# Three-stage attention, slot MoE and SoLU: 64x32 score tiles, three rounds interleaved, ten weight places, three tiles turned on TensorE

## The chip, the cores and the metric

The kernel runs on one core of one Trainium2 chip. The metric is the device time of the whole launch in microseconds (us). TensorE is called PE, VectorE DVE, ScalarE ACT, GpSimd POOL, and the queue from which all transfers are issued SP.

## What is computed

Three stages follow each other. The attention has 8 batches, 8 heads, 576 tokens and 64 values per head, with 32 "packs" per head:

```python
def sm_attn(qq, kk, vv):
    s = scale * np.matmul(qq, kk.transpose(0, 1, 3, 2))
    a = softmax(s)
    return np.matmul(a, vv)
p_packed = sm_attn(p, k, v)
out = sm_attn(q, p_packed, p_packed)
```

Its output, as x of 4608 tokens x 512, goes into a soft mixture with 32 slots, 8 experts and 1024 hidden values:

```python
logits = x @ phi
d = softmax(logits, axis=0);  c = softmax(logits, axis=1)
slot_input = d.T @ x
h = relu(slot_input[e] @ w1[e]);  slot_out[e] = h @ w2[e]
x = c @ slot_out
```

Last comes a SoLU block on 4608 tokens: `h = x @ w_in`, `solu = h * softmax(h)`, a layer norm with gain g_ln, and `ln @ w_out`. Inputs and outputs are float32.

## The kernel before

**Attention.** The work goes in four rounds of two batches (1152 tokens, nine row tiles of 128). Round i has a packing part A (pack scores against k, softmax, transposition, sums with v) and a query part B (scores of q against the packed keys, softmax, transposition, logits, the two softmaxes over slots, sums for the slots). In `full_round` part A of round i lies beside part B of round i-1, in an order written out by hand for each engine (PE from L597, ACT from L850, DVE from L1092); every engine works strictly in that order. Rounds 1 and 2 are one loop body, round 0, round 3 and the last part B are copies of it.

`scores_a` (L423, matmuls at L434) multiplies p against k. For it `pack_blocks` (L979, operations at L984 and L985) sets two heads of p in a block-diagonal 128x64 operand, so that a matmul uses 128 rows of the array and 64 columns. Four calls make a round. DVE takes the maximum (L990), ACT the exponential (L811), DVE scales the 576 columns (L999), PE transposes (L445), ACT copies (L840), and `packed` (L459) multiplies with v. `blocks_b` and `keep_pp` on ACT put the packed rows in blocks and keep a copy, `turn_pp` transposes them.

`scores_b` (L485, matmuls at L500) keeps 128 tokens of q as the operand that is loaded and streams 64 columns of the block-diagonal `ppT` past them. It gives scores with tokens on partitions: twelve matmuls for each third of a round, and sixteen where a tile lies across both batches. DVE takes maxima (L1020) and subtracts (L1021), ACT takes the exponential (L817), DVE sums (L1029 to L1031), POOL multiplies (L364), PE transposes (L510). `logits` (L524) to `slot_inputs` (L584) then make the slot sums one after the other, each with a DVE or ACT step between. `split_c` on DVE (L1071, L1072) splits the combine weights in two halves; `transpose_c` (L576) turns them, and ACT copies them to `cT`.

**Weights.** w1 and w2 are 16 pieces of 2 MB. There are eight places for them (W_PLACE), some of which are the buffers of the attention. SP issues all transfers in order. The first eight pieces are loaded as places come free, w_in (2 MB in one transfer) follows after the slots' transposition (L695), and each of the last eight pieces waits for the piece in its place to be used (`w_used`).

**Slots.** PE multiplies pieces 0 to 7 (L707) and, behind a relu, transpositions and copies, pieces 8 to 15 (L751); `turn_o` (L724) and `add_g` (L734) gather the product with w_in in two banks, from which ACT and DVE make `gmat`.

**Tiles.** 36 tiles of 128 tokens follow. `hidden` (L767) is the product c x gmat; DVE takes the maximum (L1206), ACT the exponential (L928), DVE the product (L1215). `turn_blocks` (L1224) transposes 32x32 blocks, `spill` (L307) writes them to DRAM and `regroup` (L315) reads them back regrouped, so that tokens lie along the free axis. ACT makes the high half (`high`, L921), DVE the low half (`low`, L1229), and `project` multiplies with w_out in 24 matmuls (L778, L779, L782). `hidden` runs three tiles ahead (AHEAD).

Of the kernel before, what the change touches and what calls it, by code (L numbers as in the profile page):

```python
# [11 lines left out]
P = 128  # L28
# [8 lines left out]
HALF = P // 2  # L37
TILES = B * SEQ // P
# [3 lines left out]
G4 = 4  # L42
TINY = 1e-9
# [4 lines left out]
def build(nc, q, k, v, p, phi, w1, w2, w_in, w_out, g_ln, u_dram, out):  # L48
    ctx = ExitStack()
    with ctx:  # L50
# [9 lines left out]
        arena_at = nc.sbuf_base  # L60
        arena = sb("arena", [P, 4, RT * 2 * P])
        packT_e = arena[:, 0, :].rearrange("p (g t) -> p g t", g=2)
        packs_tok = arena[:, 1, :].rearrange("p (t c) -> p t c", t=RT)
        attn = arena[:, 2, :].rearrange("p (t c) -> p t c", t=RT)
        attnT = arena[:, 3, :].rearrange("p (g t) -> p g t", g=2)
        wo_hi = over("wo_hi", [P, FC, DM], F32R, arena_at)

        kbuf = sb("kbuf", [P, PAIRS * TOK])
        vbuf = sb("vbuf", [P, RT * DM])
        qbuf = sb("qbuf", [P, PAIRS * TOK])  # L70
        slots_at = nc.sbuf_base
        wslots = sb("wslots", [P, 4, 4096])
        w_in_sb = sb("w_in_sb", [P, KC, FF])
        wo_lo = over("wo_lo", [P, FC, DM], F32R, slots_at + 3 * 16384)

        u_hi = [over(f"u_hi{s}", [P, FC, P], F32R, arena_at + 16384 + s * 4096) for s in range(2)]
        u_lo = [over(f"u_lo{s}", [P, FC, P], F32R, arena_at + 24576 + s * 4096) for s in range(2)]
        gmat = over("gmat", [P, FF], F32R, slots_at + 16384)
        c_cur = [over(f"c_cur{s}", [P, P], F32R, slots_at + 20480 + s * 512) for s in range(2)]

        e_sb = [kbuf[:, s * FF:(s + 1) * FF] for s in range(2)]
        u_sb = [vbuf[:, s * FF:(s + 1) * FF] for s in range(2)]
        sq_sb = vbuf[:, 2 * FF:3 * FF]
        y_sb = [qbuf[:, s * DM:(s + 1) * DM] for s in range(2)]
        u_blk = [qbuf[:, (s + 1) * FF:(s + 2) * FF] for s in range(2)]
        u_ff = [kbuf[:, 2 * FF:3 * FF], kbuf[:, 3 * FF:4 * FF], vbuf[:, 3 * FF:4 * FF]]
        GB = P // 32
        BLK = FF // GB
        AHEAD = 3
        CYCLE = 6  # L90

        p_raw = sb("p_raw", [P, 2 * PAIRS, PACKS])

        p_blk = w_in_sb[:, 0, 0:DM].rearrange("p (a c) -> p a c", c=2 * PACKS)
        ppT = sb("ppT", [P, 2 * PAIRS, 2 * PACKS])
        pp = w_in_sb[:, 0, DM:].rearrange("p (a c) -> p a c", c=P)
        pp_keep = w_in_sb[:, 3, 0:DM].rearrange("p (a c) -> p a c", c=P)
        c_cat = sb("c_cat", [P, RT, P])
        phi_sb = sb("phi_sb", [P, PAIRS, SLOTS])
        pphi = sb("pphi", [P, 4, SLOTS])  # L100
        small = sb("small", [P, FC * P])
        logit, c_sb, d_sb = (small[:, n * RT * SLOTS:(n + 1) * RT * SLOTS].rearrange("p (t s) -> p t s", t=RT)
                             for n in range(3))
        uT = small[:, 3 * RT * SLOTS:3 * RT * SLOTS + P].rearrange("p (a s) -> p a s", a=4)
        acc = w_in_sb[0:SLOTS, 1, 0:DM].rearrange("p (g x c) -> p g x c", g=2, x=2)
        cmax = sb("cmax", [P, SLOTS])
        mb = w_in_sb[0:SLOTS, 1, DM:DM + P]
        lT = w_in_sb[0:3 * SLOTS, 2, 0:3 * P]
        u_part = w_in_sb[:, 2, 3 * P:5 * P]
# [1180 lines left out]
```

## Time and profile before

| what | value |
|---|---|
| time, median of 3 runs | 476.15 us (475.29 to 477.13) |
| span of the profiled execution | 479.2 us |
| PE busy | 412.4 us, 86% of the span |
| DVE busy | 297.0 us, 62% |
| ACT busy | 221.0 us, 46% |
| POOL busy | 97.0 us, 20% |
| DMA | 114.24 MB, mean 238 GB/s |

Shares are of the whole span, over stages with different limits, and so the stages are read one by one. A group of matmuls can be several instructions running side by side in different parts of the array; its length is then shorter than the number times the mean. One float32 matmul appears as two instructions; a float32 transposition as one.

### The profile page before, as it was taken

How to read it: one execution, taken by the hardware profiler on the slowest of the kernel's cores; microseconds unless marked ns; L12 is line 12 of the kernel's file. 1: busy time of each engine (PE TensorE's matmuls, PEld its weight loads, DVE VectorE, ACT ScalarE, POOL GpSimd, SP SyncE). 2: the span in 40 equal slices, each digit the busy share in tenths (PEclk: the TensorE clock that was granted, in tenths of full speed). 3: DMA queues.
4: the chain of work that ended last, by engine and by line, in shares of the span. 5: the costliest groups of instructions: out<-in, count | busy, mean ns of one | idle time of the engine just before them, and what ended most of it. 6: DMA issues, size and time to landing. Idle time of an engine off the chain costs nothing.

```text
span 479.2 us, 9111 instructions
## 1 busy us (share of the span) xinstructions
PE 412.4 (86%) x3296; PEld 309.1 (64%) x3296; DVE 297.0 (62%) x421; ACT 221.0 (46%) x366; POOL 97.0 (20%) x316
## 2 busy tenths in 40 slices
PE   3679889898688778977742999999999999999997
PEld 1457657656566634354420888888888888888885
DVE  2539576746834725340047688888888888888851
ACT  1423542543432321040025566676676766666651
POOL 0006201200210210000014133333333333333310
PEclk9986599699978978989895899999999999999999
DMA  8998940933399606999604765676666666666651
GB/s 309 374 425 315 361 167 32 340 122 131 105 426 429 252 41 201 417 429 429 282 0 165 200 209 197 223 238 222 230 226 218 221 219 219 222 228 220 240 202 49
DMA packets 39964, 114.24 MB, mean 238 GB/s; under 512 B 4224, under 2 KB 23296, under 8 KB 36608
## 3 DMA queue, kind: packets, MB, share of 16 engines
q1 hardware_dynamic: 39936, 113.86, 64.0%
q8 instruction: 19, 0.31, 0.3%
q14 instruction: 9, 0.07, 0.0%
HBM read 85.53 MB, written 28.31 MB: 238 GB/s over the span
## 4 chain that ended last, share of the span: by engine, by line
PE 51%; issue 32%; DMA 8%; POOL 4%; DVE 2%; ACT 1%; SPq 1%; POOLq 0%
PE ps L778 14%; PE ps L779 14%; PE ps L782 14%; DMA arena<-w 6%; POOL arena L364 4%; PE ps L767 3%; PE ps L707 3%; DMA gl<-g_ln 2%; PE ps L751 1%; PE ps L734 1%; DMA kbuf<-u_dram 1%; DVE qbuf L1224 1%; DVE vbuf L1215 1%; ACT kbuf L928 1%; DVE st L1206 0%
## 5 line engine op out<-in xcount | busy, mean ns | idle before, releaser
L778 PE MATMUL ps<-wo_hi,u_hi 128*128 128x512 f32 x288 | 113.3, 393 | 3.8 <-ACT u_hi L921 3.8
L779 PE MATMUL ps<-wo_lo,u_hi 128*128 128x512 f32 x288 | 113.0, 392 | 0.0
L782 PE MATMUL ps<-wo_hi,u_lo 128*128 128x512 f32 x288 | 71.1, 389 | 0.0
L778 PEld LDWEIGHTS ps<-wo_hi,u_hi 128*128 128x128 f32 x288 | 54.7, 190 | 15.9 <-ACT u_hi L921 4.5
L1206 DVE TENSOR_REDUCE st<-ps 128x1 f32<-128x1024 f32 x36 | 44.0, 1221 | 30.3 <-PE ps L767 30.3
L779 PEld LDWEIGHTS ps<-wo_lo,u_hi 128*128 128x128 f32 x288 | 54.7, 190 | 11.4
L782 PEld LDWEIGHTS ps<-wo_hi,u_lo 128*128 128x128 f32 x288 | 54.1, 188 | 11.2
L928 ACT ACTIVATE kbuf<-ps,st 128x1024 f32<-128x1024 f32 x36 | 40.2, 1116 | 35.9 <-DVE st L1206 35.9
L934 ACT ACTIVATE vbuf<-vbuf,st 128x1024 f32<-128x1024 f32 x36 | 41.5, 1153 | 25.3 <-POOL st L394 25.3
L1215 DVE SCALAR_TENSOR_TENSOR vbuf<-ps,kbuf 128x1024 f32<-128x1024 f32 x36 | 44.1, 1224 | 9.0 <-ACT kbuf L928 5.6
L1224 DVE STREAM_TRANSPOSE qbuf<-vbuf 128x1024 f32<-128x1024 f32 x36 | 44.8, 1245 | 2.9 <-DVE vbuf L1215 0.2
L500 PE MATMUL ps<-ppT,qbuf 128*128 128x64 f32 (+1 forms) x320 | 39.3, 293 | 6.4 <-DVE arena L1021 4.6
L500 PEld LDWEIGHTS ps<-ppT,qbuf 128*128 128x128 f32 (+1 forms) x320 | 37.0, 204 | 9.6 <-DVE arena L1021 5.7
L942 ACT ACTIVATE qbuf<-ps,st 128x512 f32<-128x512 f32 x36 | 24.8, 690 | 18.6 <-PE ps L782 18.3
L767 PE MATMUL ps<-gmat,c_cur 128*128 128x512 f32 x72 | 23.3, 409 | 11.5 <-POOL c_cur L382 10.1
L364 POOL TENSOR_TENSOR arena<-arena,ssum 128x768 f32<-128x768 f32 x12 | 17.7, 1479 | 74.0 <-DVE ssum L1031 74.0
L434 PE MATMUL ps<-kbuf,w_in_sb 128*64 128x288 f32 x128 | 23.4, 488 | 9.5 <-DMA kbuf<-k 7.5
L817 ACT ACTIVATE arena<-arena 128x768 f32<-128x768 f32 x12 | 10.1, 843 | 45.2 <-DVE arena L1021 45.2
L1229 DVE TENSOR_TENSOR u_lo<-kbuf,u_hi 128x1024 fp32r<-128x1024 f32 x24 | 29.1, 1214 | 1.9 <-ACT u_hi L921 1.9
L394 POOL TENSOR_TENSOR st<-st,consts 128x1 f32<-128x1 f32 x36 | 6.8, 190 | 107.7 <-DVE vbuf L1215 107.7
L921 ACT ACTIVATE u_hi<-kbuf 128x1024 fp32r<-128x1024 f32 x24 | 25.2, 1051 | 3.5 <-DMA kbuf<-u_dram 3.5
L767 PEld LDWEIGHTS ps<-gmat,c_cur 128*128 128x128 f32 x72 | 13.7, 194 | 16.0 <-POOL c_cur L382 11.2
(147 smaller groups left out, 553.6 us busy)
## 6 DMA issues: line engine op xcount, KB each, us to landing
u_dram<-qbuf SPq DMA_DIRECT2D x36, 512.0 KB, 2.7
wslots<-w SPq DMA_DIRECT2D x7, 2048.0 KB, 17.5
kbuf<-u_dram SPq DMA_DIRECT2D x96, 128.0 KB, 2.7
kbuf<-k SPq DMA_DIRECT2D x8, 1152.0 KB, 7.2
vbuf<-v SPq DMA_DIRECT2D x4, 2304.0 KB, 10.7
qbuf<-q SPq DMA_DIRECT2D x4, 2304.0 KB, 9.4
out<-qbuf SPq DMA_DIRECT2D x36, 256.0 KB, 2.3
arena<-w SPq DMA_DIRECT2D x3, 2048.0 KB, 16.5
```

The source lines that it names most:

```text
L364: nc.gpsimd.tensor_tensor(a3, a3, ssum[:, r, :].unsqueeze(2).to_broadcast([P, 3 * HEADS, PACKS]), ALU.mult).then_inc(attn_ready, 1)
L500: last = nc.tensor.matmul(ps[r0:r0 + rows, bank + c // 512, c % 512 + a * 64:c % 512 + a * 64 + 64], q_t[:, a, t * P + r0:t * P + r0 + row ...
L767: last = nc.tensor.matmul(ps[:, 2 * (x % 3) + f, :], c_cur[x % 2][:, :], gmat[:, f * 512:(f + 1) * 512], start=True, stop=True)
L778: nc.tensor.matmul(ps[:, bank, :], u_hi[buf][:, fc, :], wo_hi[:, fc, :], start=fc == 0, stop=False)
L779: nc.tensor.matmul(ps[:, bank, :], u_hi[buf][:, fc, :], wo_lo[:, fc, :], start=False, stop=False)
L782: last = nc.tensor.matmul(ps[:, bank, :], u_lo[buf][:, fc, :], wo_hi[:, fc, :], start=False, stop=fc == FC - 1)
L928: nc.scalar.activation(e_sb[x % 2], ps[:, b:b + 2, :].rearrange("p a b -> p (a b)"), ACT.Exp, bias=st[:, x % CYCLE, 0:1], accum_out=st[:, ...
L934: nc.scalar.activation(sq_sb, u_sb[x % 2], ACT.Square, bias=st[:, x % CYCLE, 4:5], accum_out=st[:, x % CYCLE, 3:4]).then_inc(sq_ready, 1)
L1206: nc.vector.tensor_reduce(st[:, x % CYCLE, 0:1], ps[:, b:b + 2, :], AX.XY, ALU.max, negate=True)\
L1215: nc.vector.scalar_tensor_tensor(u_sb[x % 2], ps[:, b:b + 2, :].rearrange("p a b -> p (a b)"), 1.0, e_sb[x % 2], ALU.mult, ALU.mult, accum ...
L1224: nc.vector.transpose(u_blk[x % 2], u_sb[x % 2]).then_inc(blk_ready, 1)
L1229: nc.vector.tensor_tensor(by_chunk[0], u_ff[x % 3].rearrange("p (j q r) -> p q j r", j=GB, q=FC), by_chunk[1].bitcast(F32), ALU.subtract). ...
```

## The change

- Scores use the array in tiles of 64 rows and 32 columns, one head per tile, four heads in the columns and two in the rows; the row halves write to different banks. `pack_scores` needs no block-diagonal operand. `query_scores` loads the packed keys and streams 288 tokens of q; its scores come out with packs on partitions, are copied to `eT` by ACT (one half) and DVE (the other), and `turn_scores` transposes them with 18 transpositions a round.
- The packing softmax isn't scaled over its 576 columns; `normal_pp` scales the 128 packed columns of each batch after the product with v.
- A round has three parts instead of two: packing of round j+1 (a), query softmax of round j (b), and slots of round j-1 (c). They stand in one order per engine, with six passes (j from -1 to 4) written out without a loop. Four PSUM places (Q0, Q1, T0, T1) are shared, each with a semaphore of its own.
- The split of the combine weights moves from DVE to POOL; the scaling of w_out on POOL is cut into eight pieces, spread behind rounds 0, 1 and 2. The sum of d comes from a column of ones beside `attn`, without matmuls of its own.
- There are ten weight places. Pieces 0 to 9 are loaded before the slots' stage; piece 10 waits for `w_used` 1, pieces 11 to 15 and w_in (in four transfers) for `w_used` 7.
- The first three tiles are transposed by PE from `u_sb` into PSUM, and `high` and `low` read them from there; no spill and no regroup for these.

```diff
-                for n in range(2):
-                    for j in range(2):
-                        last = nc.tensor.matmul(ps[64 * j:64 * j + 64, s1_bank(i, u) + n, 0:SEQ // 2], p_blk[:, b * 4 + 2 * g + j, :],
-                                                k_t[:, 2 * g + j, 2 * b + n, :], start=True, stop=True)
+            def pack_scores(i, b):
+                pe.wait_ge(k_in[b], 16 * (i + 1))
+                pe.wait_ge(ps_ready, i + 1)
+                for g in range(2):
+                    fill(f"Q{g}", ("E", i, b, g))
+                for n in range(2):
+                    for x in range(PAIRS):
+                        for g in range(2):
+                            last = nc.tensor.matmul(ps[32 * x:32 * x + 32, 2 * g + n, 0:NH],
+                                                    p_raw[HALF * g:HALF * g + HALF, 4 * b + x, :],
+                                                    k_t[HALF * g:HALF * g + HALF, x, b * SEQ + n * NH:b * SEQ + (n + 1) * NH],
+                                                    start=True, stop=True)
...
+            def query_scores(j, b, n):
+                pe.wait_ge(q_in[b], 16 * (j + 1))
+                pe.wait_ge(tr_out[b], number["ppT", j, b])
+                fill(f"Q{n}", ("S", j, b, n))
+                c = b * SEQ + n * NH
+                for x in range(PAIRS):
+                    for g in range(2):
+                        last = nc.tensor.matmul(ps[32 * x:32 * x + 32, 2 * n + g, 0:NH],
+                                                ppT[HALF * g:HALF * g + HALF, b, 32 * x:32 * x + 32],
+                                                q_t[HALF * g:HALF * g + HALF, x, c:c + NH], start=True, stop=True)
+                last.then_inc(s2t_done, 1)
...
+            def turn_scores(j, r):
+                pe.wait_ge(q_out[1 if r != 1 else 0], number["S", j, min(r, 1), 1 if r != 1 else 0])
+                pe.wait_ge(q_out[0], number["S", j, min(r, 1), 0])
+                wait(pe, s_sub, 3 * j + r)
+                for t in range(3):
+                    c = (3 * r + t) * P
+                    for g in range(2):
+                        last = nc.tensor.transpose(s2[:, (2 * t + g) * P:(2 * t + g + 1) * P], eT[:, g, c:c + P], ident[:, :])
...
+            load_packs(0)
+            load_k(0, 0)
+            load_k(0, 1)
+            load_v(0)
+            load_q(0, 0)
+            load_q(0, 1)
...
+            load_packs(1)
+            load_k(1, 0)
+            load_k(1, 1)
+            sp.dma_start(wslots[:, 3, :], w_out).then_inc(w_out_in, 16)
+            load_v(1)
+            load_weights(0)
+            load_q(1, 0)
+            load_q(1, 1)
...
+            sp.wait_ge(gu_done, ROUNDS)
+            load_weights(9)
+            sp.wait_ge(w_used, 1)
+            load_weights(10)
+            sp.wait_ge(w_used, 7)
+            load_w_in(0)
+            load_weights(11)
+            load_weights(12)
+            load_w_in(1)
+            load_weights(13)
+            load_weights(14)
+            load_w_in(2)
+            load_weights(15)
+            load_w_in(3)
...
+            for x in range(TURNED):
+                turn_tile(x)
+                project_hi(0, x)
+                hidden(0, x + AHEAD)
+                project_lo(0, x)
...
+            for j in range(ROUNDS + 1):
+                if j < ROUNDS:
+                    normalise_b(j, 0)
+                    normalise_b(j, 1)
+                if j > 0:
+                    combine(j - 1)
+                if j < ROUNDS:
+                    normalise_b(j, 2)
+                if j < 3:
+                    scale_w_out(*((0, 3), (3, 3), (6, 2))[j])
...
+                if isinstance(m, int) and tile(m, x) < TURNED:
+                    act.wait_ge(ut_psum, x + 1)
+                    wait(act, o_psum, x - 1)
+                    nc.scalar.activation(u_hi[x % 2][:, :, :].rearrange("p q s -> p (q s)"),
+                                         ps[:, 2 * x:2 * x + 2, :].rearrange("p a b -> p (a b)"), ACT.Copy)\
+                      .then_inc(hi_ready, 1)
```

The order on PE for one pass is, with the parts' letters: query scores of the first batch (b), transposition of the second batch's packed rows (b), last third of attention (c), score transpositions and phi (b), query scores of the second batch (b), logits (c), pack scores of the first batch (a), score transpositions (b), logits turned (c), first third of attention (b), pack scores of the second batch and packs turned (a), score transpositions (b), maxima (c), first batch packed (a), slot sums (c), second third of attention (b), packed rows turned (a), slots and combine weights (c), and the second batch packed (a).

## Rows read from the trace of the kernel before

**Rows 1.** Windows: length, busy us of each engine (instructions), granted clock, DMA share, GB/s
```profile
74.46:113.14 38.68, 34.16 (x418) 25.54 (x416) 26.14 (x55) 16.08 (x35) 5.11 (x4) 0.87 0.49 183
...
189.84:206.26 16.42, 15.17 (x136) 4.81 (x136) 5.54 (x2) 1.02 (x1) 0.00 (x0) 1.00 0.98 393
...
246.13:263.62 17.49, 3.64 (x8) 1.67 (x9) 12.00 (x14) 8.44 (x14) 5.67 (x24) 0.62 0.33 114
...
289.20:476.00 186.80, 186.79 (x825) 154.34 (x823) 143.75 (x148) 122.29 (x179) 55.77 (x233) 1.00 0.63 214
```

**Rows 2.** Chain that ended last, in order of time: start, length, what
```profile
189.88 7.12 PE ps L707 x64
...
206.26 26.82 DMA arena<-w
233.22 3.57 PE ps L751 x64
...
239.52 1.93 PE ps L751 x64
...
246.13 0.75 PE ps L767 x2
...
263.62 0.80 PE ps L778
...
282.87 0.45 PE ps L767 x2
...
476.03 0.69 ACT qbuf L942
```

**Rows 3.** Timeline of PE in the attention: start, length, operation, [idle before]
```profile
7.45 5.18 PE L434 MATMUL ps<-kbuf,w_in_sb 128*64 128x288 f32 x24 [7.45 <-DMA kbuf<-k]
...
22.80 1.73 PE L459 MATMUL ps<-vbuf,arena 128*32 128x64 f32 x80
...
73.47 1.06 PE L584 MATMUL ps<-w_in_sb,small 64*32 64x128 f32 x16
74.46 2.89 PE L500 MATMUL ps<-ppT,qbuf 128*128 128x64 f32 x24
77.29 1.19 PE L434 MATMUL ps<-kbuf,w_in_sb 128*64 128x288 f32 x8
...
83.20 0.87 PE L445 MATMUL ps<-ident,arena 128*128 128x128 f32 x6
85.54 4.63 PE L500 MATMUL ps<-ppT,qbuf 128*128 128x64 f32 x24 [1.46 <-DVE arena L1021]
...
98.43 1.49 PE L524 MATMUL ps<-arena,pphi 128*32 128x384 f32 x15
...
162.13 1.08 PE L593 MATMUL ps<-wslots,ones 128*128 128x512 f32 x2
...
172.14 2.78 PE L524 MATMUL ps<-arena,pphi 128*32 128x384 f32 x16 [0.67 <-ACT arena L847]
```

**Rows 4.** Groups of DVE by line and form, 0 to 250 us: busy, mean ns
```profile
L999 DVE TENSOR_SCALAR arena<-arena,esum 128x576 f32<-128x576 f32 x16 | 14.9, 931 | 0.6
L990 DVE TENSOR_REDUCE nmax<-ps 128x1 f32<-128x576 f32 x16 | 12.0, 748 | 15.1 <-PE ps L434 15.1
...
L1072 DVE TENSOR_TENSOR c_cat<-small,c_cat 128x576 fp32r<-128x576 f32 x4 | 3.0, 758 | 0.1
```

**Rows 5.** Timeline of POOL and DVE in one round
```profile
81.83 1.48 POOL L364 TENSOR_TENSOR arena<-arena,ssum 128x768 f32<-128x768 f32 x1 [12.54 <-DVE ssum L1031]
82.01 1.62 DVE L999 TENSOR_SCALAR arena<-arena,esum 128x576 f32<-128x576 f32 x1
...
105.88 0.52 DVE L999 TENSOR_SCALAR arena<-arena,esum 128x576 f32<-128x576 f32 x1
```

**Rows 6.** The page's rate of all transfers in 40 equal slices of the span
```profile
GB/s 309 374 425 315 361 167 32 340 122 131 105 426 429 252 41 201 417 429 429 282 0 165 200 209 197 223 238 222 230 226 218 221 219 219 222 228 220 240 202 49
```

**Rows 7.** The page's group of the high half of a tile: busy, mean ns, idle before
```profile
L921 ACT ACTIVATE u_hi<-kbuf 128x1024 fp32r<-128x1024 f32 x24 | 25.2, 1051 | 3.5 <-DMA kbuf<-u_dram 3.5
```

More of the change, by code:

```diff
@@ L42 @@
 G4 = 4
+PLACE = 4096
+PITCH = 260
+TURNED = 3
+AHEAD = 3
+CYCLE = 6
 TINY = 1e-9
@@ L79, in build @@
[L79 to L87, printed above, removed]
@@ L101, in build @@
[L101 to L108, printed above, removed]
@@ L110, in build @@
+        lT = mix[0:3 * SLOTS, 2304:2688]
+        mb = mix[0:SLOTS, 2688:2816]
+        u_part = mix[:, 2816:3072]
+        pphi = [mix[:, 3072 + 128 * n:3200 + 128 * n].rearrange("p (g b s) -> p g b s", g=2, b=2) for n in range(2)]
         ident = sb("ident", [P, P])
         ones = sb("ones", [P, P])
+        same = sb("same", [P, 4, SLOTS])
+        uT = sb("uT", [P, 4, SLOTS])
+        acc = sb("acc", [P, P])
+        cmax = sb("cmax", [P, SLOTS])
+        cmax4 = sb("cmax4", [P, 4, SLOTS])
@@ new lines, in build, with place_at @@
+        h_sb = mix[:, 1280:2304]
+        slot_outT = mix[:, 2304:2816].rearrange("p (k r s) -> p k r s", k=KC, r=4)
+        o_sb = [region[:, 6 * PLACE + 256 * n:6 * PLACE + 256 * (n + 1)] for n in range(2)]
+        def place_at(n):
+            return slots_at + n * PLACE * 4 if n < 3 else region_at + (n - 3) * PLACE * 4
+        wo_lo = over("wo_lo", [P, FC, DM], F32R, slots_at + 3 * PLACE * 4)
+        wo_hi = over("wo_hi", [P, FC, DM], F32R, place_at(6))
+        gmat = over("gmat", [P, FF], F32R, place_at(7))
@@ L167, in build @@
+        blk_out = [sem(f"blk_out{n}") for n in range(2)]
+        uff_in = [sem(f"uff_in{n}") for n in range(3)]
         block = ctx.enter_context(nc.Block())
@@ new lines, in combine @@
+            def combine(n):
+                pool.wait_ge(c_sum, n + 1)
+                nc.gpsimd.tensor_tensor(c_sb, c_sb, rsum[:, :].unsqueeze(2).to_broadcast([P, RT, SLOTS]), ALU.mult)\
+                  .then_inc(pool_step, 1)
+                pool.wait_ge(pool_step, 2 * n + 1)
+                wait(pool, tc_done, 3 * n)
+                twice = c_sb.unsqueeze(2).to_broadcast([P, RT, 2, SLOTS])
+                high, low = (c_cat[:, :, :].rearrange("p t (a n s) -> p t a n s", a=2, n=2)[:, :, :, x, :] for x in range(2))
+                nc.gpsimd.tensor_copy(high.bitcast(F32R), twice).then_inc(pool_step, 1)
+                pool.wait_ge(pool_step, 2 * n + 2)
+                nc.gpsimd.tensor_tensor(low.bitcast(F32R), twice, high, ALU.subtract).then_inc(cc_ready, 1)
@@ L902, in _ @@
+            for j in range(-1, ROUNDS + 1):
+                one_round(j)
             for gg in range(2):
@@ L943, in scaled_out @@
                   .then_inc(y_ready, 1)
-            for x in range(AHEAD):
-                exp_h(0, x)
-                square(0, x)
+            exp_h(0, 0)
+            exp_h(0, 1)
             high(0, 0)
+            square(0, 0)
+            exp_h(0, 2)
+            square(0, 1)
+            high(0, 1)
+            square(0, 2)
             for x in range(CYCLE):
```

1484 lines of the change are left out of this document (756 added, 728 removed).

## The prediction

> **What bounds the kernel now.** I read the windows by stage first, then the chain that ended last, then PE's timeline, because the shares of the whole span mix three stages.
>
> From 289 to 476 us PE is busy for all of 186.8 us at full clock [rows 1]. The change leaves the work of these tiles as it is. So what can be won lies before about 283 us, where the fourth tile's projection begins, right behind the `hidden` at 282.87; from there to the last copy at 476.03 there are 192.7 us [rows 2], and the span ends 3.2 us later.
>
> The attention ends at 189.9, where the slots' matmuls begin [rows 2]. A full round takes 38.68 us; PE is busy for 34.16 of them, DVE for 26.14, and the granted clock is 0.87 of full [rows 1]. So PE is nearly the bound, with 4.5 us of waiting between. The transfers aren't: 183 GB/s in that round against 425 to 429 where they run full [rows 1, 6].
>
> The slots' stage runs from 189.88 to 246.13, 56.2 us [rows 2]. Transfers run at 393 GB/s at its start [rows 1], and one wait on the chain ends with a weight piece at 233.22. From `hidden` at 246.13 to the fourth tile's projection there are 37.2 us, of which the first 17.5 are the way of the first tile through DRAM, with PE busy for 3.64 only [rows 1, 2].
>
> **Scores.** A call of `scores_a` is 8 instructions in 1.19 us, two column halves side by side [rows 3]: four steps of 0.24 and 0.23 of filling. In the new form 16 instructions of the same 288 columns fill eight tiles. If all eight run side by side that is two steps, 0.48 + 0.23 = 0.7 us; if only the four column tiles do, it is 1.2. Below 0.5 it can't well come, since 80 small instructions took 1.73, 22 ns each [rows 3]. I take 0.7, for `slot_inputs` already sets two row halves writing to different banks side by side: 16 instructions of 128 columns (0.107 each by the same scale) take 1.06 and not 1.9 [rows 3]. Packing scores go from 4 x 1.19 = 4.8 to 2 x 1.2 = 2.4 a round. Query scores go from about 8.5 (three groups like the 2.89 one) to 4 x 0.7 = 2.8, plus 18 transpositions at 0.87 for six [rows 3], 2.6. With 0.7 for the sums of ones, PE saves 2.4 + 3.1 + 0.7 = 6.2 a round, and 1.7 more where a query group ran at half clock (4.63 against 2.89). 34.16 becomes 26 to 27.
>
> **DVE.** Out go four scalings of 576 columns (0.93 each) and the split of the combine weights (2 x 0.76) [rows 4], with the block building 5.8 in all. In come two copies of 576 columns from PSUM, 0.75 each by the maximum over as many [rows 4], and small scalings, 0.9 together. 26.14 becomes about 22.5, and 24 with the gaps between some fifty operations. The split costs POOL about 2 x 1.1 us by its 1.48 for 768 columns [rows 5]; only `turn_c`, late in the pass, waits for it. If it came late it would cost up to 2.2 a pass.
>
> **Interleaving.** I laid the three queues side by side for a full pass with these durations at full clock. PE waits 1.0 us for the first third of the softmax (subtraction, exponential, sums, POOL's 1.48), 0.6 for the second exponential of the packing, about 0.5 at the combine weights; the last of the pass comes at 26.8. Two things lengthen it. While POOL multiplied, a DVE scaling took 1.62 instead of 0.52 [rows 5]; in the new order the `inverse_a` of the second batch falls into POOL's third multiplication, +1.2 at most. And a clock of 0.87 stays likely, since short waits stay: it costs PE some 3 us, part of which falls into waits. I take 30.5 a full pass, between 26.8 (neither) and 35 (below).
>
> The passes: packing alone ends at 21.5 (before, the same point was 22.80 + 1.73 = 24.5 [rows 3]; the scaling between exponential and transposition, and half the scores, are gone). Pass 0 has no slot work. That is some 7 us of PE: 14.7 from the logits at 98.43 to the next round at 113.14, less 2.6 of packing, 2.4 of scores, 0.7 of turning and 2 of waits [rows 3]; 23 us are left, to 44.5. Then q of round 1 must be there: SP has queued 18.7 MB up to it, the half that is needed first 17.5. At 309 and 374 GB/s for the first two slices and 425 behind [rows 6] that is about 46.5 with landing. So pass 1 starts there, not earlier. Passes 1 and 2 take 61, to 107.5; their transfers, 9.3 MB each, take 22 us of 30 and are hidden. If a pass got below 27, they wouldn't be. Pass 3 has no packing (9 less) but the eight column sums at 0.9 each (two instructions in 1.08 with overlap [rows 3]): 26.5, to 134. Pass 4 is the slot work alone, a chain of small steps: before, 172.14 to 189.88 [rows 2, 3]; 17 us, to 151. That is 39 earlier.
>
> **Ten places.** The slots' PE work is the same. Pieces 0 to 9 are there by then. A new wait stands on SP: `w_used` 7, with all of pieces 11 to 15 and w_in queued behind it. It is raised some 14.6 us into the stage (7.12 a four pieces, relu and turning between [rows 2]); behind it 12 MB have to come in before piece 15's matmuls, 5 x 2.1 + 3 x 0.5: 30 us at 425 GB/s with landing. Piece 15 starts at 44.8 and 6.6 lie behind it (239.52 to 246.13 [rows 2]), so the stage takes 52 instead of 56.2. If PE's cold start behind a wait (3.57 for 64 against 1.93 [rows 2]) falls on the last piece, 2 to 4 more. `hidden` starts at 203.5.
>
> **Turned tiles.** Spill, regroup and the 32x32 transposition of the first tile go: behind maximum, exponential and product come eight transpositions, about 1.1 by six in 0.87 [rows 3], and `high`, 1.05 [rows 7]. With 0.75 for `hidden` [rows 2] and three steps of DVE and ACT over 1024 columns at about 1.2, the first projection starts 6.6 after `hidden` instead of 17.5. Given back: the projection of each of the next two tiles waits for its turning and `high`, 2.2 each; the start at half clock stays; and the fourth tile, whose `hidden` now follows the first projection, still goes through DRAM, 17.5 and a turn in DVE's order. It is ready at about 31 after `hidden`, 6 less than the 37.2 of before. So the fourth tile's projection starts at 234.5.
>
> **Sum.** 234.5 + 192.7 + 3.2 = 430.4 as a profiled span, against 479.2. The median of the runs lies 3 us under the span, so I forecast 427.
>
> **Rivals.**
> *The copies set the pace.* Scores now leave PSUM twice, and DVE has some fifty steps in a fixed order among three rounds. If it stays at the share it had, 26.14 of 38.68, its 24 us make passes of 35. Then passes 0 to 3 are about 3, 4.5, 4.5 and 3 longer: 442. For it speaks that PE and DVE now have nearly equal work; against it that only 2 us of waits came out of the queues. The Trainium skill, "TensorEngine Tiling (Array Packing)", Performance Considerations, says that tiling speeds up TensorE but not the emptying of PSUM, which may become the bottleneck; no row here shows by how much, and it would stand for this rival.
> *Row tiles don't run side by side.* 0.5 more for each of eight calls, 4 a full pass, some 13 in all: 440. Or the change doesn't speed up scores at all, and the rest stands.
> *No half clock and no hold by POOL.* Passes of 27, then paced by transfers: about 414.
> *Slower than before.* The fixed orders lock: PE waits for DVE of one round while DVE waits for PE of another, and their work adds instead of overlapping, 26 + 22 = 48 a full pass. Then the attention ends near 213 and the time is 489. It decides from 43 a full pass on, 12.5 more in each of four. Against it: in no place of the queues as I laid them does either wait over 1.5 us.
>
> **Chances.** Forecast, 414 to 436: 0.56. Copies or rows of tiles: 0.26, to 450. Under 414: 0.10. Above 450 and still faster: 0.04. Slower or the same: 0.04. The range 412 to 450 leaves out under 2 in 10 and takes in 440 and 442. A measurement of this kernel can tell about 0.5% from no change; faster by more than that 0.95, same 0.01, slower 0.04.
>
> **What would show it.** A full pass (from one first query score to the next) of 30; sixteen score instructions in 0.7; no PE wait over 1.5 in it. The first slot matmul near 151, `hidden` near 203, a wait for the last pieces in the slots' stage. The first projection 6.6 after `hidden`. The tiles behind as long as before. I am wrong if a score group takes 1.2, if DVE's maxima wait for nothing and PE waits for DVE, or if the fourth tile's projection waits long for its regroup.

## The result and the profile after

The changed kernel takes 439.48 us (median of 4 runs, 436.23 to 441.21) against 476.31 for the kernel before (475.29 to 477.13): a ratio of 0.920, 95% interval 0.914 to 0.926. The forecast was 427. The range 412 to 450 holds the time; the likeliest case's own range, 414 to 436, misses it by 3.5.

Four lines of the page of after: the span, the busy time of the engines, the instruction queue (packets, MB, share), and the chain that ended last by engine.

```profile
span 438.2 us, 9488 instructions
PE 372.2 (85%) x3503; PEld 270.6 (62%) x3503; DVE 273.4 (62%) x396; ACT 216.1 (49%) x354; POOL 107.6 (25%) x331
...
q8 instruction: 24, 0.39, 0.4%
...
PE 66%; DVE 13%; DMA 11%; issue 4%; ACT 4%; SPq 1%; POOL 0%; DVEq 0%; ACTq 0%
```

"issue" has 4% of the chain, 17 us over all engines: time in which the engine waited for nothing that the profile shows. My sum had no term for it. Next the windows of after, cut where a pass, the slots' stage, the head of the tiles and the rest begin (columns as in [rows 1]):

```profile
24.68:49.21 24.53, 16.96 (x375) 10.67 (x374) 16.42 (x32) 11.27 (x23) 5.28 (x4) 0.99 1.02 411
49.21:77.22 28.01, 24.56 (x466) 15.63 (x465) 21.30 (x49) 14.83 (x32) 10.17 (x10) 0.95 1.03 409
77.22:109.26 32.04, 24.53 (x469) 15.24 (x465) 22.79 (x49) 14.68 (x32) 11.34 (x11) 0.95 0.91 360
109.26:133.10 23.84, 20.72 (x244) 11.49 (x240) 17.42 (x38) 8.32 (x17) 7.18 (x6) 1.00 0.86 328
133.10:152.65 19.55, 11.59 (x97) 7.11 (x97) 6.65 (x23) 4.96 (x12) 2.73 (x3) 0.74 0.37 137
152.65:206.76 54.11, 41.45 (x681) 23.27 (x681) 13.71 (x10) 8.28 (x9) 0.52 (x2) 1.00 0.69 274
206.76:241.93 35.17, 26.53 (x110) 20.59 (x111) 20.09 (x22) 18.08 (x28) 9.43 (x40) 0.90 0.22 73
241.93:438.20 196.27, 193.09 (x850) 159.40 (x850) 149.91 (x156) 128.54 (x188) 60.08 (x246) 1.00 0.62 212
```

A full round of 38.68 us [rows 1] became passes of 28.0 and 32.0. Both hold the same 24.5 us of PE work, so the 4.0 us between them are waits. By place: the attention ends 37.2 us earlier (152.65 against 189.88 [rows 2]), the slots' stage is 2.1 shorter, the head of the tiles (from the first `hidden` to the fourth tile's projection) 2.0 shorter, the tiles behind are 0.4 longer. That is the 41.0 us between the spans, 479.2 and 438.2. The medians lie only 36.8 apart: the profiled execution of before was longer than the timed ones, and nothing shows in which stage, so each of these differences can be too large by up to some 4 us.

PE's timeline of after, the score groups and all waits for issue (start, length, operation, idle before):

```profile
24.23 0.69 PE L267 MATMUL ps<-region 128*32 128x64 f32 x22 [1.10 <-issue]
...
27.91 0.81 PE L289 MATMUL ps<-region,mix 64*32 64x288 f32 x16
...
31.04 0.68 PE L289 MATMUL ps<-region,mix 64*32 64x288 f32 x5 [1.27 <-issue]
...
48.58 0.94 PE L267 MATMUL ps<-region 128*32 128x64 f32 x23 [1.41 <-issue]
...
57.64 1.20 PE L240 MATMUL ps<-region,mix 64*32 64x288 f32 x32
...
79.83 2.17 PE L289 MATMUL ps<-region,mix 64*32 64x288 f32 x29 [1.94 <-issue]
...
88.43 1.20 PE L240 MATMUL ps<-region,mix 64*32 64x288 f32 x32 [1.18 <-issue]
...
104.85 0.31 PE L267 MATMUL ps<-region 64*32 64x64 f32 x6 [0.34 <-issue]
...
179.29 0.64 PE L550 MATMUL ps<-wslots,c_cat 128*32 128x128 f32 x14 [1.56 <-issue]
...
187.42 0.85 PE L550 MATMUL ps<-wslots,c_cat 128*32 128x128 f32 x21 [1.52 <-issue]
```

Two readings. Sixteen score instructions take 0.8, thirty-two 1.20: the eight tiles run side by side, as assumed. And eight waits for issue make 10.3 us; the kernel before had three, 2.7 us in all. All but one fall in the middle of a group: 14 products of w2 wait, although 50 of the same piece with the same operands had just run. Not all of them are on the chain that ended last. It has four, 5.5 us. The one at 48.58 lies beside a transfer of p that the chain follows instead, and the two in the slots' stage lie beside the last weight pieces:

```profile
38.78 13.22 DMA mix<-p
```

### The profile page after: what moved, and what is told of

It reads as the page before. It is cut to its first block, busy times and chain, and to the rows that moved or that the text cites. A ratio compares the mean times of both kernels' runs of the same rounds, so it can differ in the third digit from the quotient of the medians.

```text
span 438.2 us, 9488 instructions
## 1 busy us (share of the span) xinstructions
PE 372.2 (85%) x3503; PEld 270.6 (62%) x3503; DVE 273.4 (62%) x396; ACT 216.1 (49%) x354; POOL 107.6 (25%) x331
## 4 chain that ended last, share of the span: by engine, by line
PE 66%; DVE 13%; DMA 11%; issue 4%; ACT 4%; SPq 1%; POOL 0%; DVEq 0%; ACTq 0%
PE ps L587 15%; PE ps L588 15%; PE ps L594 14%; DMA region<-w 7%; PE ps L571 3%; DMA mix<-p 3%; PE ps L511 3%; PE ps L289 2%; PE ps L240 2%; PE ps L267 2%; DVE smax L1079 2%; DMA region<-k 1%; PE ps L336 1%; DVE nmax L1043 1%; DVE st L1258 1%
## 5 line engine op out<-in xcount | busy, mean ns | idle before, releaser
L979 ACT ACTIVATE wslots<-ps,st 128x1024 f32<-128x1024 f32 x36 | 40.2, 1117 | 35.5 <-DVE st L1258 35.5
L984 ACT ACTIVATE wslots<-wslots,st 128x1024 f32<-128x1024 f32 x36 | 41.5, 1153 | 22.6 <-POOL st L814 22.6
L1268 DVE SCALAR_TENSOR_TENSOR wslots<-ps,wslots 128x1024 f32<-128x1024 f32 x36 | 44.1, 1224 | 10.5 <-ACT wslots L979 7.3
L1287 DVE TENSOR_TENSOR u_lo<-wslots,u_hi 128x1024 fp32r<-128x1024 f32 x33 | 40.1, 1215 | 6.0 <-ACT u_hi L972 6.0
L1276 DVE STREAM_TRANSPOSE wslots<-wslots 128x1024 f32<-128x1024 f32 x33 | 41.1, 1245 | 2.3
L767 POOL TENSOR_TENSOR region<-region,ssum 128x768 f32<-128x768 f32 x12 | 17.8, 1480 | 89.9 <-DVE ssum L1093 89.9
L972 ACT ACTIVATE u_hi<-wslots 128x1024 fp32r<-128x1024 f32 x33 | 34.7, 1051 | 1.7 <-DMA wslots<-u_dram 1.7
L992 ACT ACTIVATE wslots<-ps,st 128x512 f32<-128x512 f32 x36 | 24.7, 687 | 15.9 <-PE ps L594 15.9
L814 POOL TENSOR_TENSOR st<-st,consts 128x1 f32<-128x1 f32 x36 | 6.8, 190 | 98.1 <-DVE wslots L1268 98.1
L850 ACT ACTIVATE region<-ps,nmax 128x576 f32<-128x576 f32 x16 | 11.8, 738 | 17.8 <-DVE nmax L1043 17.6
L821 POOL TENSOR_TENSOR st<-st,consts 128x1 f32<-128x1 f32 x36 | 19.8, 549 | 2.8
L251 PE MATMUL ps<-ident,region 128*128 128x128 f32 x72 | 13.3, 299 | 7.4 <-ACT region L850 7.1
```

The source lines that it names most:

```text
L972: nc.scalar.activation(u_hi[x % 2][:, :, :].rearrange("p q (j r) -> p q j r", j=GB), u_ff[x % 3].rearrange("p (j q r) -> p q j r", j=GB, q ...
L979: nc.scalar.activation(e_sb[x % 2], ps[:, b:b + 2, :].rearrange("p a b -> p (a b)"), ACT.Exp, bias=st[:, x % CYCLE, 0:1], accum_out=st[:, ...
L984: nc.scalar.activation(sq_sb, u_sb[x % 2], ACT.Square, bias=st[:, x % CYCLE, 4:5], accum_out=st[:, x % CYCLE, 3:4]).then_inc(sq_ready, 1)
L992: nc.scalar.activation(y_sb[x % 2], ps[:, 6 + x % 2, :], ACT.Copy, scale=st[:, x % CYCLE, 7:8])\
L1268: nc.vector.scalar_tensor_tensor(u_sb[x % 2], ps[:, b:b + 2, :].rearrange("p a b -> p (a b)"), 1.0, e_sb[x % 2], ALU.mult, ALU.mult, accum ...
L1276: nc.vector.transpose(u_blk[x % 2], u_sb[x % 2]).then_inc(blk_ready, 1)
```

## The experiments

Times are device us, each against runs of the kernel before on the same chip (medians 475.4 to 476.4, and 479.1 beside the shifted stream); positions ("first slot matmul", "hidden", "fourth projection") come from each run's own timeline or chain. Passes are numbered as in the prediction, -1 to 4.

**The changed kernel again**, as the reference for the edits below.

> The changed kernel unaltered, as the yardstick for the runs beside it. Every theory expects the same time again, 437 to 442 us, and the same stalls of TensorE in the same places (about 10 us of waits put down to issue before 210 us).

Measured: 439.4 (436.48 to 440.47), ratio 0.922 (0.916 to 0.928). First slot matmul at 151.53, `hidden` at 205.33. Waits for issue stand at the same places as in after but for the smallest. Four executions have this very attention: after, this run, and two below that change only the head of the tiles. Their first slot matmul comes at 152.65, 151.53, 148.95 and 150.42. So differences under some 4 us in that position are not read as effects below.

**Interleaving undone**: the slot work of a pass runs as a block of its own, before packing and queries, on PE, ACT and DVE, and comes first on POOL too.

```diff
-    one_round(j)
+    one_round(j, False)   # slot part of round j - 1 alone
+    one_round(j, True)    # packing of j + 1, queries of j
```

> Undoes the interleaving of the third part alone: in each pass every engine does the slot work of the round before first, and then packing and query work as in the changed kernel. Theory A (interleaving hides the chain of small slot steps; it, more than the smaller tiles, brings the attention's 37 us): each of passes 1 to 3 becomes about a bare slot chain (19.5 us in pass 4) plus a pass without slots (24.5 us in pass 0), 44 us and not 28, 32 and 24; the first slot matmul moves from 152.7 to about 195 and the time to about 480. Rival B (the gain is that of the score tiles and the copies; the order matters little): the first slot matmul stays below 165 and the time below 452.

Measured: 484.14 us in one execution, first slot matmul at 193.43. Its two full passes by windows:

```profile
68.55:109.81 41.26, 28.71 (x461) 17.20 (x462) 22.23 (x49) 15.29 (x32) 10.21 (x9) 0.79 0.66 251
109.81:153.99 44.18, 29.84 (x461) 18.68 (x462) 22.60 (x48) 15.46 (x32) 9.16 (x8) 0.81 0.43 150
```

With the slot work as a block the attention ends even 3.5 us later than before the change. The saved work (24.5 us of PE instead of 34.2) brings nothing in this order: where it is taken out, waits stand. DVE's 22 us are no more here than in after, so it is the order that adds 12 to 13 us a pass. Some 4 to 5 of them go with the granted clock, 0.8 instead of 0.95: the same instructions keep PE busy 28.7 and 29.8 us. This isn't the order of the kernel before, which had the slot work beside the packing too; the new score tiles in that order were not run.

**Query scores made twice**, each group of 16 instructions issued again into the same places.

```diff
-    for x in range(PAIRS):
+    for x in [y for _ in range(2) for y in range(PAIRS)]:
```

> Every group of query scores is computed twice into the same place; nothing else. That is 16 groups more by 0.48 us of two steps each, 7.7 us of TensorE in all. Theory A (TensorE's work with its small waits sets the length of a pass): 5 to 8 us slower than the changed kernel, the attention's end moves by as much. Rival B (the copies and VectorE's fixed order set it): under 2.5 us, the doubled groups fall into TensorE's waits.

Measured: 455.6 (453.73 to 455.7), 16 more for about 8 us of added work. The first slot matmul moves by 12, to 163.53; the slots start cold, that is at a lower granted clock (7.64 for their first 48 products, 5.36 in after), and waits for issue lie in other groups. A microsecond of PE work in a pass costs its whole price or more.

**Query maxima taken twice** on DVE.

```diff
+    link(nc.vector.reduce_max(smax[:, r, :], ...))
     nc.vector.reduce_max(smax[:, r, :], ...)
```

> Each of the 12 maxima over the query scores on VectorE (0.95 us) is computed twice; nothing else: 12 us of VectorE in all. Theory A (TensorE sets the length of a pass): under 6 us slower, half of the doubled time is hidden. Rival B (VectorE's order sets it): 9 to 13 us slower. If both this and the doubled scores come at nearly their full price, the two engines hand over to each other in a chain and neither alone is the bound.

Measured: 447.11 (443.67 to 447.22); first slot matmul at 160.04, 8.5 later for 12 us of DVE work. So neither engine alone is the bound, although DVE is busy for 21 to 23 of a pass: PE and DVE hand one another their results, and a step added on either side costs most of its length. The Trainium skill, "TensorEngine Tiling (Array Packing)", PSUM Bottleneck, says that emptying PSUM may bind once TensorE is sped up; by these 8.5 of 12 us DVE's steps that read PSUM are part of the bound here, and by the 12 for 8 of the run before they aren't all of it.

**Packs of the next round scaled later**, behind the copies of the query scores instead of at the end of the pass. The reason to try: DVE of after waits for the packs `p`, which are queued behind the large transfers.

```diff
     evacuate_scores(j, 1)
+    if a: scale_packs(i)
...
-    if j + 2 < ROUNDS: scale_packs(j + 2)
```

> Moves one VectorE step: the scaling of the next round's p stands no longer at the end of a pass, ahead of the copies of the new query scores, but behind them, ahead of the sums. In the changed kernel VectorE waits there for the transfer of p three times, 6.3 us in all, and it is on the chain once for 13.2 us of landing. Theory A (that wait is on the path): 2 to 5 us faster, pass 1 begins its score transposition without waiting. Rival B (another wait, q or k, is right behind it, since the transfers run at 409 GB/s there): within 1 us of the changed kernel.

Waits by engine and line (us in total, times, longest), up to 150 us; the first line is of after, the other two are of this run:

```profile
DVE mix L1038 <- DMA mix<-p: 6.3, 3, 2.9
```

```profile
DVE mix L1038 <- DMA mix<-p: 2.9, 1, 2.9
...
PE ps L240 <- DVE mix L1038: 1.1, 1, 1.1
```

The wait falls by 3.4 us, and nothing is won: 441.91 (441.55 to 444.27), first slot matmul at 151.68. PE now waits for the scaling, and the slots start cold (7.48). PE's waits for issue before 110 us came to 3.6 here, 7.6 in the reference run, and the attention ended at the same time: so fewer of them didn't make it shorter either. The wait that was taken away was only the first of several.

**Weights loaded later**: pieces 0 to 3 behind the last query data, so that fewer bytes stand in the queues in passes 1 and 2.

```diff
-    load_weights(0)      # behind v of round 1
...
     load_q(3, 1)
+    for n in range(4): load_weights(n)
```

> Loads weight pieces 0 to 3 behind q of the last round instead of between the rounds' transfers; nothing else. Theory A (TensorE's waits for issue, 1.1 to 1.9 us each, come where the next stretch of unrolled instructions is fetched while the transfer queues are full): with 8.4 MB less in the way the waits for issue before 110 us fall from about 7 us to under 3, and the attention ends 3 to 6 us earlier. Rival B (they come from the length of unrolled code whatever the queues do): the waits stay, and the time moves by less than 1.5 us. In both, p and k arrive sooner.

Measured: 435.93 (434.64 to 438.42), 3.5 under the reference run, with ranges that overlap; first slot matmul at 149.98. Windows of the reference run, then of this run (last column: GB/s):

```profile
70.00:80.00 10.00, 8.39 (x180) 5.19 (x172) 6.15 (x20) 3.41 (x7) 7.05 (x7) 0.93 1.02 383
100.00:110.00 10.00, 9.65 (x213) 6.08 (x205) 6.30 (x20) 4.27 (x9) 6.24 (x6) 0.90 0.69 254
```

```profile
70.00:80.00 10.00, 9.10 (x209) 5.88 (x199) 7.25 (x22) 4.42 (x9) 6.76 (x7) 1.00 0.42 138
100.00:110.00 10.00, 7.53 (x174) 5.45 (x172) 5.09 (x16) 4.45 (x9) 5.90 (x6) 1.00 0.99 416
```

The wait of 1.80 at 80 us is gone where the rate fell to 138 GB/s. Where it rose to 416, at 108, there is now one of 1.54 that the reference run hadn't. Before 110 us the waits for issue fell only from 7.6 to 6.2 in sum, and the expectation of under 3 was wrong: a transfer that is put off fills the queues at another place.

**TensorE's stream shifted**: small products, whose result nothing uses, ahead of its first operation.

```diff
     pe.wait_ge(const_step, 3)
+    for _ in range(40):
+        nc.tensor.matmul(ps[:, 7, 0:16], ident[:, :], ident[:, 0:16], start=True, stop=True)
```

> Forty products of 16 columns are put ahead of TensorE's first operation, where it waits for its first keys anyway; their result is used by nothing, the computation is whole. So every later instruction of TensorE stands 40 pairs of matmul and weight load later in its stream, and nothing else is moved. Theory A (the waits that the profile puts down to issue belong to fixed places of the instruction stream, about 123 pairs apart): each moves 40 pairs ahead in the work. In the slots' stage the two waits inside the products with w2, now after 50 of 64 and after 43 of 64 of a piece, come after 10 and after 3; the one in the first packing, after 14 of the last 36 products, comes some 15 products into the 40 before; each is 1 to 2 us long, and the time stays within 1% of the changed kernel's. Rival B (the waits belong to the work: to the piece, its buffer or the operation that they stand in): they stay after 50 and 43 of 64 and after 14 of 36.

The filler was larger than I had written: one float32 product is two instructions, so the shift is 80 pairs and not 40, and they took 17.25 us instead of the 7.5 that PE waits anyway. The times, 445.05 and 446.22 in the two shorter executions and 453.07 and 454.19 in the others, say nothing more for that reason. The filler and the waits for issue of this run:

```profile
1.72 17.25 PE L491 MATMUL ps<-ident 128*128 128x16 f32 x80 [1.72 <-POOL ident L762]
...
37.58 0.70 PE L289 MATMUL ps<-region,mix 64*32 64x288 f32 x11 [1.76 <-issue]
...
61.54 0.71 PE L289 MATMUL ps<-region,mix 64*32 64x288 f32 x12 [1.12 <-issue]
...
69.75 0.71 PE L240 MATMUL ps<-region,mix 64*32 64x288 f32 x14 [1.17 <-issue]
```

None of the old places has a wait. What the waits have in common is how many matmuls PE has run since its start when it waits, counted by windows from 0 to each wait:

```
after                217  341        586             1077 1199 1444       2185 2312
interleaving undone       341        586             1077      1444            2312 2439
weights later        217  341        586                  1199      1567  2185 2312
query scores twice   217  342        589  713  838        1205                       2568
stream shifted            344             713  836
```

The counts lie on one ladder with steps of 122 to 129 matmuls, whatever work stands there: in the shifted stream 344 is a query score group of another batch half, and 836 is 14 instructions from the end of a packing score group. With the interleaving undone the wait at 1077 comes before a transposition, where after has a query score:

```profile
91.69 0.52 PE L322 MATMUL ps<-ident,region 128*128 128x128 f32 x3 [0.26 <-issue]
```

So theory A holds in its main point: the waits belong to places of the instruction stream. The kernel before has another stream, with a loop in it; its three waits, at 220, 2015 and 2142, have the step between the last two only. The distances that I had written (10 and 3 of a piece) could not be seen, because no wait came in the slots' stage of this run.

The page of after puts 24 packets of 0.39 MB on the instruction queue, 16 KB each, and counts their time on the engines that move the data. A longer stream has more of them. The first line is of the doubled query scores, with 256 matmuls and as many weight loads more, the second of the shifted stream, with 80 more:

```profile
q8 instruction: 26, 0.43, 0.4%
```

```profile
q8 instruction: 25, 0.41, 0.4%
```

Two packets for 256 pairs of matmul and load is one for 128, near the step of the ladder. That PE waits for such a packet is the reading that fits best. It is argued, not shown, and why only some packets come late stays open. Transfers at full rate aren't enough: the shifted run passes the places 2185 and 2312 between 180 and 190 us, at 423 GB/s, without a wait; after waits at both, at 421 from 170 to 190. Nor must data move during the wait: in the run named "together" below a wait of 1.15 at 73.56 stands beside 8 GB/s.

**No tile turned by TensorE**: all tiles through DRAM, with the first tiles' order as before.

```diff
-TURNED = 3
+TURNED = 0
```

> Undoes the turning of the first three tiles alone: all 36 go through DRAM in the order of the kernel before. By the prediction the fourth tile's projection moves 6 us later. By the traces (35.2 us from hidden to the fourth projection against 37.2 before) it moves by only 2. Theory A (the gain was given back to the half clock, the three waits for the high half and the fourth tile's way through DRAM): 1 to 3 us slower than the changed kernel. Rival B (35.2 was one execution's accident): 5 to 7 us slower.

Measured: 438.09 (436.64 to 442.78), the same within the interval. From `hidden` (202.39) to the fourth projection it takes 38.0 us; 35.2 with the turned tiles. So turning brings 2.8 us by the phase, of the 6 that I had forecast (1.5 to 3.0 against the heads of the other runs that have it unaltered, 35.0 to 36.5), and the time alone can't show it.

**Clock kept into the first projection**: three products whose result nothing uses, in the waits around the first tile's turning.

```diff
+    if x == 0: warm(2)
     turn_tile(x)
+    if x == 0: warm(1)
```

> Three more float32 matmuls of 512 columns, whose result is thrown away, fill TensorE's wait between the first hidden product and the first projection. Theory A (the first projection's 14 matmuls at 0.43 us instead of 0.23 come from the lower clock after that wait): the first projection takes 3.7 to 4.5 us instead of 6.3 for its first 16 matmuls, and the time falls by 1 to 3 us. Rival B (the third tile's wait for its high half or the fourth tile's way through DRAM is what counts, and swallows it): the projection is faster, but the fourth tile's projection starts within 0.7 us of where it did, and the time stays.

PE's timeline at the first projection: the line of after, then four lines of this run.

```profile
214.12 0.63 PE L588 MATMUL ps<-wo_lo,u_hi 128*128 128x512 f32 x1
```

```profile
210.98 0.40 PE L588 MATMUL ps<-wo_lo,u_hi 128*128 128x512 f32 x1
...
215.94 0.73 PE L571 MATMUL ps<-gmat,c_cur 128*128 128x512 f32 x2 [1.37 <-POOL c_cur L811]
...
220.49 0.50 PE L587 MATMUL ps<-wo_hi,u_hi 128*128 128x512 f32 x1 [1.11 <-ACT u_hi L974]
```

The sixteen instructions run at full pace, every 0.23 instead of 0.43 us, and the next `hidden` then waits 1.37 for POOL. From `hidden` (203.88) to the fourth projection (239.57) it is 35.7, no less than 35.2. But the third tile's projection ran at the lower clock for part of its length in this run: 5.34 us up to the next `hidden`, at a granted clock of 0.68, and 3.71 in after. So the edit's own gain doesn't show here. Time 437.04 (435.73 to 437.7).

**Small additions left out**: the 1e-9 that is added to each softmax sum before its reciprocal is missing in this kernel. That takes away six small DVE steps a full pass, two of which can fall beside POOL's multiplication.

```diff
-    link(nc.vector.tensor_scalar(e, e, TINY, None, ALU.add))
     link(nc.vector.reciprocal(e, e))
```

> Leaves out the additions of 1e-9 to the sums of the three softmaxes on VectorE (a sum whose largest term is 1 isn't changed by it in float32): six small steps a full pass, 1.0 us, and with them the step that took 1.41 us instead of 0.15 while GpSimd multiplied. Theory A (VectorE's order and that hold are on the path of a pass): the first slot matmul comes 3 to 6 us earlier, the time falls by 2 to 6 us. Rival B (TensorE alone sets the pass): less than 1 us.

DVE's timeline of after: the same step twice, the second time beside POOL's multiplication (105.64 to 107.12).

```profile
100.57 0.15 DVE L1050 TENSOR_SCALAR esum<-esum 128x2 f32<-128x2 f32 x1
...
105.66 1.49 DVE L1050 TENSOR_SCALAR esum<-esum 128x2 f32<-128x2 f32 x1
```

Without it the step on `acc` behind comes at 106.41 instead of 107.38, and DVE then waits 1.98 for PE, as it waits 1.89 in after; some 1 us is kept to the next pass. First slot matmul at 151.52, 437.13 (435.79 to 441.41): at most 2 us, and not told from none.

**Together**: later weights, kept clock, no small additions, and pieces 11 and 12 loaded as soon as their places come free.

```diff
-    sp.wait_ge(w_used, 7)
-    load_w_in(0)
-    load_weights(11)
+    sp.wait_ge(w_used, 2)
+    load_weights(11)
+    sp.wait_ge(w_used, 3)
```

> Puts together the edits that helped or should: weight pieces 0 to 3 loaded later (435.9 measured alone), clock kept over the first tile (437.0 alone), small additions left out, and pieces 11 and 12 loaded at their own w_used 2 and 3 instead of behind 7, so that TensorE's waits for transfers in the slots' stage (1.8 us) go. If the gains add, 427 to 431 us. If they hide each other, as the cover of one wait by the next would make them, 432 to 436.

Measured: 432.8 (430.27 to 434.81), ratio 0.909 (0.906 to 0.912). That is in the range that I had written for gains that hide each other. No transfer is waited for in the slots' stage; `hidden` at 202.04, fourth projection at 236.13. With the first and the third projection both at full pace the head takes 34.1 here.

**Together, with the clock kept in pass 4**: the same with six products, whose result nothing uses, in the waits of the last pass, and `high` of the third tile ahead of the fifth tile's exponential on ACT.

```diff
     column_max(n)
+    if not b: idle_work()
...
-    exp_h(0, x + AHEAD)
     if x == 1: high(0, x + 1)
+    exp_h(0, x + AHEAD)
```

> The kernel of the run before with six float32 matmuls of 256 columns, whose result is thrown away, in the waits of the last pass (slot work alone, granted clock 0.5 to 0.75 there), and the third tile's high half ahead of the fifth tile's exponential on ScalarE. Theory A (the lower clock lengthens the chain of the last pass and the start of the slots' stage): 2 to 5 us faster than the run before, gather and combine transpositions at full clock (1.63 and 1.35 instead of 2.94 and 2.18). Rival B (the chain is made of VectorE and ScalarE steps, and the extra matmuls stand in its way): within 1 us of it or slower.

Measured: 430.23 (428.11 to 431.03), ratio 0.904 (0.902 to 0.907), the fastest version, 2.6 under the run before it, with ranges that just overlap. PE's timeline, one line of the run before and then this run's: the end of pass 4, the first slot matmuls, the third tile's wait.

```profile
145.36 2.18 PE L394 MATMUL ps<-ident,c_cat 128*128 128x128 f32 x9
```

```profile
142.59 1.20 PE L394 MATMUL ps<-ident,c_cat 128*128 128x128 f32 x9
...
145.40 5.36 PE L526 MATMUL ps<-wslots,slotT 128*32 128x512 f32 x48 [0.38 <-DVE slotT L1252]
...
222.25 0.47 PE L602 MATMUL ps<-wo_hi,u_hi 128*128 128x512 f32 x1 [1.21 <-ACT u_hi L989]
```

The first slot matmul comes at 145.40 and not 149.39. Of these 4.0 us 2.1 lie before pass 4, where the two kernels are the same. Pass 4 itself takes 17.5 at a granted clock of 0.90, and 19.4 at 0.72 in the run before. The run without turned tiles and the one with the clock kept in the first projection had 17.6 and 17.9 in pass 4 without the six products, at 0.90 and 0.81, so it isn't shown that the products brought the 1.9. The slot sums, of which I had expected 1.63, still take 2.94. The slots no longer start cold, 5.36 as in after and not 6.72. The third tile's wait for `high` is 1.21 instead of 2.42 in after; the head takes 34.0 us, no less than the 34.1 of the run before, where that wait is 2.46.

## Why the prediction was right, and where its size was off

**Direction and main mechanism: right.** The forecast put 39 us of the gain into the attention; 37.2 came there. Undoing the interleaving takes all of it back, so the order is needed for it. The work saved is needed too: in the new order the doubled scores cost their whole price. How the 37.2 us split between the two was not measured.

**Scores: right.** 0.7 a group of sixteen was taken, 0.8 and 0.6 (half of 1.20) measured in after. The rival that row tiles don't run side by side is out. PE's work in a full pass is 24.5 us, against the 26 to 27 laid down; DVE's is 21.3 and 22.8, against 22.5 plus gaps. The rival of the copies is wrong in its size (passes of 35) and right in that doubled maxima cost 8.5 us.

**Passes: the sum right by luck, the terms off against one another.** Measured minus forecast, by where each begins and ends:
- Pass -1 ends at 24.7, not 21.5. There is a wait for issue of 1.10, and 80 packing products took 2.83 instead of the 1.73 of [rows 3].
- Pass 1 starts at 49.2, not 46.5. Not q was waited for, as I had written; pass 0 itself took 24.5 with a wait for issue of 1.27 and one of 1.41.
- Passes 1 and 2 took 28.0 and 32.0 against 30.5 each. The granted clock was 0.95 and not near 0.87, which gains; 3.5 us of waits for issue stand in pass 2, one of them 1.94 long where no PE wait over 1.5 was to be.
- Pass 3 took 23.8 against 26.5; pass 4 took 19.5 against 17, at a granted clock of 0.74. I had priced the last pass by [rows 2, 3] without asking for the clock; where it stayed at 0.81 to 0.90 the pass took 17.5 to 17.9.

The attention ends 1.7 us late: 2.7 late into pass 1, 3.6 won in passes 1 to 3, 2.6 lost in pass 4. Two terms were missing. One is the waits for issue, 7.2 us of them before 110 us and 5.5 on the chain. The other is DVE's wait for the packs `p` of round 2, which holds up its queue at the start of pass 1 (the transfer of 13.22 us on the chain). What either is worth isn't shown: in the run with the packs scaled later the waits for issue came to 3.6 us and the waiting for `p` was 3.4 us less, and the attention ended no earlier.

**Ten places: nearly right.** The stage took 54.1 us against 52 (the sum's 203.5 for `hidden` is half a us more than 151 and 52, so against it 1.6 are missing). SP's first issue behind `w_used` 7, then the wait for the last pieces on the chain of after, with the first product behind it:

```profile
167.31 0.33 SPq L651 DMA_DIRECT2D region<-w_in  x1
```

```profile
171.04 28.93 DMA region<-w
200.01 2.00 PE ps L550 x64
...
206.76 0.75 PE ps L571 x2
```

`w_used` 7 came 14.7 us into the stage, as worked out. The 30 us were counted from there to piece 15's products; they took 32.7, 167.31 to 200.01. That is the term that was too small: the transfers ran at 202 GB/s for the first 3.7 us, in which SP was still issuing them, and only then at 432. From piece 15's products to `hidden` it is 6.75 against 6.6. The two waits for issue, 3.1 us, lie beside the transfers and add nothing on the chain.

**Turned tiles: the first right, the fourth not.** The first projection starts 6.76 us after `hidden`; 6.6 was forecast. The fourth starts at 35.2 and not 31. I had let the fourth tile's own way through DRAM set that moment. PE's waits in after say something else:

```profile
211.32 1.09 PE L577 MATMUL ps<-ident,wslots 128*128 128x128 f32 x8 [2.67 <-DVE wslots L1268]
213.52 0.80 PE L587 MATMUL ps<-wo_hi,u_hi 128*128 128x512 f32 x1 [1.11 <-ACT u_hi L966]
...
224.49 0.50 PE L587 MATMUL ps<-wo_hi,u_hi 128*128 128x512 f32 x1 [1.11 <-ACT u_hi L966]
...
234.02 0.47 PE L587 MATMUL ps<-wo_hi,u_hi 128*128 128x512 f32 x1 [2.42 <-ACT u_hi L966]
```

The three turned tiles stand ahead of the fourth in PE's order and start 11.0, 9.5 and 7.9 us apart. In the stretch behind, 36 tiles less three take 196 us, under 6 each. I had named 2.2 for each of two tiles; the third's `high` also stood behind an exponential of the fifth on ACT. A faster first projection gave 35.7 where the third one was slower in turn, and 34.1 where it wasn't; a shorter wait for `high` added nothing to that (34.0). The rest is a chain of maxima, exponentials, products and high halves in turn, on DVE and ACT; no run took it apart, so how much of it could go stays open.

**From span to time: off by 4.7.** I took the median to lie 3 us under the span, because the profiled execution of before did (479.2 against 476.15). In the listed runs the time is 1.8 above the run's own span: 440.03 against 438.2 for the profiled run of after. The profiled execution of before was simply a longer one (by the same 1.8 the timed ones were 473.5 to 475.3 long), and its difference was no constant of the kernel. The miss of 12.5 is then 7.8 in the span (1.7 attention, 1.6 slots, 4.2 head, 0.4 behind, each rounded) and 4.7 here.

**Slower than before:** the fixed orders didn't lock. All of PE's waiting came to 3.5 and 7.5 us in the two full passes, which took 28.0 and 32.0; from 43 on it would have decided. The run without interleaving shows what 41 to 44 a pass would give.

## What to carry to other kernels

When two engines are both busy for most of a round and hand results back and forth, as in this kernel, shorter work brought nothing where the small steps stood in a block; it paid with independent work of other rounds between the handovers, which also went with a higher granted clock (0.95 against 0.8). Price each added microsecond on either engine at most of its length, and expect that a wait which is taken away uncovers the next. Before a position in one trace is read as an effect, ask how far it moves between executions of the same stream: here by 3.7 us. A sum made from one execution's span must be held against the scatter of spans between runs before a fixed offset to the time is read from it.

## What the hardware showed that I had not expected

- TensorE's waits for issue, 0.2 to 3.2 us each, came at places 122 to 129 matmuls apart, counted from the start of the program, and only at some of those places. 256 matmuls and loads more brought two packets more on the instruction queue. The kernel before had three such waits, the denser one eight; why is open.
- A DVE step over 2 columns took 0.15 us, and 1.49 us when it fell beside POOL's multiplication; [rows 5] had shown it for a long step only.
- Forty float32 products of 16 columns with a full 128x128 weight took 17.25 us, 0.43 each, and the loads of the weights were busy for 17.14 of them: with so few columns it was not the columns that set the price. The score groups just behind still took 2.17 instead of 1.20, so part of it can be the lower clock.
